# Attention of the first tile: k and q loaded first, values up to five pairs behind; block means as four column tiles; another order of the weight splits

## Chip, cores and metric

One core of a Trainium2 chip runs the whole kernel in one launch. The metric is device time in microseconds (us), the median of several runs. The engines are TensorE (PE; its weight loads are PEld), VectorE (DVE), ScalarE (ACT), GpSimd (POOL) and SyncE (SP), which issues the DMAs. Each engine works through its own list of instructions in order, and semaphores join the lists.

## The reference

Attention over a local window and over block summaries, then two feed-forward layers. Two batches, 8 heads, 768 positions, head size 64; model width 512, inner width 2048; everything is float32.

```python
k_sum = k.reshape(B, H, nb, 32, D).max(axis=3)
v_sum = v.reshape(B, H, nb, 32, D).mean(axis=3)
scores = concat(where(|i - j| < 16, scale * q @ k.T, -1e9), scale * q @ k_sum.T + log(32))
x = softmax(scores) @ concat(v, v_sum)
h = x @ w_in1;  x = (h * cos(h)) @ w_out1
h = x @ w_in2;  out = (h * tanh(softplus(h))) @ w_out2
```

## The kernel before

The 1536 tokens are three tiles of 512. Each tile's attention is cut into 8 "pairs" j (two heads by 256 positions, in NB = 4 blocks of 64 queries). Each layer has 48 steps n: three tiles by 16 chunks of 128 inner columns. A step is `first_product(n)` (h, 12 matmuls of 512 columns), an elementwise chain, and `second_product(n)` (12 more), which trails by two steps in the first layer and by three in the second. Every operand of these products is split into a high and a low part (`_hi`, `_lo`), so each product is made of three.

All order is written out by hand, one list for each engine.

- **Attention of the first tile** (pairs 0 to 7) comes before everything else. For a pair: POOL gathers the keys (`gather_keys`, L386) and the block maxima (`add_maxima`, L398); PE computes `scores(j)` (L500), DVE masks them (`mask_scores`, L798), ACT takes exponentials (L671), DVE normalises (L811), PE transposes (L517), ACT copies that (`copy_probs_t`, L679), PE weighs the values (`weigh_values`, L531), ACT takes the high part of x (`x_hi_part`, L691) and DVE the low part (`x_lo_part`, L821). The loops are at L613 (PE), L722 (ACT), L850 (DVE) and L462 (POOL). `weigh_values(j)` writes one of two PSUM banks and so waits for `x_lo_part(j - 2)` (L537).
- **Block means of v** (`sum_values`, L489): 6 matmuls with 24 stationary columns and 512 moving ones. `copy_vsum` (L687) brings the result to SBUF, and SP sends it from there into the rows of the value tiles by DMA (L331). Every `weigh_values` waits for that.
- **Loads**: SP issues k and q of the four head pairs in turn (L323), then weights of chunks 0 and 1, then waits for the block means. ACT's queue issues v's rows for the block means and the value windows at the same time (L667).
- **First layer, n = 0 to 31**: beside the products the attention of the other 16 pairs runs, one pair for two steps. ACT needs an exponential table for the pair and a sine table for the cosine, and so loads a table twice for two steps (L739, L754). For n < 12 it also takes the high part of the weights of chunk n + 4 (L698), and POOL takes the low parts (`split_in`, `split_out`, L408 and L414) and then the low part of g (`g_lo_part`, L422).
- **Last tile of the first layer, n = 32 to 47**: the weights of the second layer come in, chunk by chunk, and are split; the last splits reach into steps 48 to 51.
- **Second layer** (L654, L762, L879): the chain exponential, clamp, logarithm, exponential goes to and fro between ACT and DVE once a step.

Of the kernel before, what the change touches and what calls it, by code (L numbers as in the profile page):

```python
# [11 lines left out]
ALU = mybir.AluOpType  # L12
# [27 lines left out]
def attention_ffn(nc, q, k, kw, v, vw, w_in1, w_out1, w_in2, w_out2, out):  # L40
    PAIRS = q.shape[0]
# [17 lines left out]
    LAG2 = 3  # L59
    AHEAD = 2  # L60
    EARLY_CHUNKS = 4
    LN = math.log(BLOCK)
    SCALE = 1.0 / math.sqrt(D)
    PAIR = plan(PAIRS)
    assert PAIRS == NT * FIRST and MIX == 2 * (PAIRS - FIRST)

    with ExitStack() as ctx:
# [54 lines left out]
        vsum = place("vsum", [P, DM])[0]  # L122
# [20 lines left out]
        q_early = [early(f"q_early{j}", [P, NB, 2, QB]) for j in range(FIRST)]  # L143
# [3 lines left out]
        probs_t.append(early("probs_t1", [P, NB * P]))  # L147
# [3 lines left out]
        average = early("average", [P, VC, NS])  # L151
# [31 lines left out]
        def probs_t_tile(j):  # L183
            return probs_t[j % 2 if j < FIRST else 0]
# [13 lines left out]
        def vsum_bank(b):  # L198
            return ps[0:NS, 5 if b == 0 else 7, 0:DM]
# [47 lines left out]
        wout_hi_done = sem("wout_hi_done")  # L247
        win_split = sem("win_split")
# [22 lines left out]
        def v_rows_load(eng, b):  # L271
            for i in range(2):
                if b > 0:
                    eng.wait_ge(vsum_mm, b)
                eng.dma_start(v_rows[b][i][:].rearrange("r c d -> r (c d)"), v[b, i]).then_inc(vrow_in[i], 16)


        def vsum_part(b, p, copies):
            return vsum[b * D:b * D + NS, p * P:(p + 1) * P].unsqueeze(1).broadcast_to([NS, copies, P])
# [3 lines left out]
        def _(sp):  # L283
# [5 lines left out]

            def load_q(j):  # L290
                sp.dma_start(q_early[j][:].rearrange("r i h s -> r (i h s)"), q[j]).then_inc(q_in[j], 16)

            def load_keys_q(j):
# [3 lines left out]
                sp.dma_start(q_ring[j % 2][:].rearrange("r i h s -> r (i h s)"), q[j]).then_inc(kq_in[j % 2], 16)  # L297
# [24 lines left out]

            for p in range(NP):  # L323
                load_k(0, p)
                load_q(2 * p)
                load_q(2 * p + 1)
            load_w(0)
            load_w(1)
            sp.wait_ge(vsum_sb, 1)
            for p in range(NP):  # L330
                sp.dma_start(v_early[WIN:KC, 2 * p:2 * p + 2].rearrange("r j i d -> r (j i) d"),  # L331
                             vsum_part(0, p, 2 * NB)).then_inc(vsum_in[p], 16)
            for j in (FIRST, FIRST + 1):
                load_keys_q(j)
                load_v(j)
                load_w(j - FIRST + 2)
            for p in range(NP):
                load_k(1, p)
            v_rows_load(sp, 1)
# [629 lines left out]
```

## Time and profile before

| what | us |
|---|---|
| median of 3 runs (640.1 to 645.44) | 645.01 |
| the profiled execution | 645.1 |
| its span, first to last instruction | 643.0 |
| PE busy in the span | 608.7 (95%) |
| DVE, ACT, POOL busy | 464.3, 308.0, 255.1 |
| mean granted TensorE clock | 0.988 |

A page of the profile gives busy time, a chain of work followed back from the last instruction, and groups of instructions; the trace behind it can be asked for a stretch's instructions in order of time (timeline), for busy time by stretch (windows table) and for waits with what released them. In a timeline, `[1.57 <-DMA v_early<-vsum]` says that the engine sat idle for 1.57 us before the instruction and what ended that.

### The profile page before, as it was taken

How to read it: one execution, taken by the hardware profiler on the slowest of the kernel's cores; microseconds unless marked ns; L12 is line 12 of the kernel's file. 1: busy time of each engine (PE TensorE's matmuls, PEld its weight loads, DVE VectorE, ACT ScalarE, POOL GpSimd, SP SyncE). 2: the span in 40 equal slices, each digit the busy share in tenths (PEclk: the TensorE clock that was granted, in tenths of full speed). 3: DMA queues.
4: the chain of work that ended last, by engine and by line, in shares of the span. 5: the costliest groups of instructions: out<-in, count | busy, mean ns of one | idle time of the engine just before them, and what ended most of it. 6: DMA issues, size and time to landing. Idle time of an engine off the chain costs nothing.

```text
span 643.0 us, 8428 instructions
## 1 busy us (share of the span) xinstructions
PE 608.7 (95%) x3000; PEld 481.4 (75%) x3000; DVE 464.3 (72%) x837; ACT 308.0 (48%) x617; POOL 255.1 (40%) x242
## 2 busy tenths in 40 slices
PE   3989899999999999999999978999999999999986
PEld 3465677778888888888888856777787777777764
DVE  2667787686677666588877678777778877777775
ACT  2565566654766555233333543444454444544442
POOL 4446666662112212148999553222222222222221
PEclk9979899999999999999999999999999999999998
DMA  9899131122111210023222200000010000100001
GB/s 305 258 356 350 48 111 45 44 59 75 45 44 45 69 37 0 17 65 99 98 93 84 70 0 1 0 2 2 0 66 0 1 1 1 67 0 1 0 1 65
DMA packets 29848, 42.22 MB, mean 66 GB/s; under 512 B 10864, under 2 KB 13168, under 8 KB 29808
## 3 DMA queue, kind: packets, MB, share of 16 engines
q1 hardware_dynamic: 28624, 38.55, 18.6%
q10 hardware_dynamic: 1184, 3.15, 1.5%
q8 instruction: 24, 0.39, 0.3%
q14 instruction: 16, 0.13, 0.1%
HBM read 37.36 MB, written 3.15 MB: 63 GB/s over the span
## 4 chain that ended last, share of the span: by engine, by line
PE 41%; issue 31%; POOL 10%; DVE 8%; ACT 6%; DMA 2%; SPq 0%; POOLq 0%; ACTq 0%; DVEq 0%
PE ps L608 18%; POOL g_lo L429 9%; PE ps L569 6%; PE ps L571 6%; PE ps L570 6%; PE ps L513 2%; DMA q_early<-q_dram 2%; PE ps L544 1%; ACT probs L675 1%; PE ps L496 1%; DVE arg L846 1%; PE ps L528 1%; ACT arg L758 1%; ACT L739 1%; ACT L754 1%
## 5 line engine op out<-in xcount | busy, mean ns | idle before, releaser
L569 PE MATMUL ps<-x_hi,win_hi 128*128 128x512 f32 x384 | 154.6, 403 | 0.0
L571 PE MATMUL ps<-x_hi,win_lo 128*128 128x512 f32 x384 | 151.4, 394 | 0.0
L570 PE MATMUL ps<-x_lo,win_hi 128*128 128x512 f32 x384 | 150.7, 392 | 0.0
L429 POOL TENSOR_TENSOR g_lo<-g_raw,g_hi 128x512 fp32r<-128x512 f32 x47 | 60.6, 1288 | 197.3 <-ACT g_hi L708 197.3
L425 POOL TENSOR_TENSOR g_lo<-arg,g_hi 128x512 fp32r<-128x512 f32 x48 | 65.5, 1364 | 120.7 <-ACT g_hi L705 120.7
L774 ACT ACTIVATE tmp_a<-tmp_b,bias_two 128x512 f32<-128x512 f32 x48 | 34.8, 724 | 148.0 <-DVE tmp_b L903 148.0
L886 DVE TENSOR_SCALAR tmp_b<-tmp_b 128x512 f32<-128x512 f32 x48 | 52.1, 1085 | 60.5 <-ACT tmp_b L767 60.5
L758 ACT ACTIVATE arg<-arg,bias_halfpi 128x512 f32<-128x512 f32 x48 | 34.8, 724 | 116.2 <-DVE arg L846 116.1
L571 PEld LDWEIGHTS ps<-x_hi,win_lo 128*128 128x128 f32 x384 | 72.5, 189 | 16.5
L569 PEld LDWEIGHTS ps<-x_hi,win_hi 128*128 128x128 f32 x384 | 72.7, 189 | 16.1
L608 PE MATMUL ps<-wout_hi,g_hi 128*128 128x512 f32 x188 | 75.9, 404 | 9.1 <-POOL g_lo L429 7.9
L570 PEld LDWEIGHTS ps<-x_lo,win_hi 128*128 128x128 f32 x384 | 72.8, 189 | 15.4
L608 PE MATMUL ps<-g_hi,wout_hi 128*128 128x512 f32 x192 | 78.0, 406 | 2.5 <-POOL g_lo L425 2.5
L608 PE MATMUL ps<-g_hi,wout_lo 128*128 128x512 f32 x192 | 76.0, 396 | 0.0
L608 PE MATMUL ps<-g_lo,wout_hi 128*128 128x512 f32 x192 | 75.7, 394 | 0.0
L608 PE MATMUL ps<-wout_lo,g_hi 128*128 128x512 f32 x188 | 74.9, 399 | 0.0
L608 PE MATMUL ps<-wout_hi,g_lo 128*128 128x512 f32 x188 | 74.8, 398 | 0.0
L411 POOL TENSOR_TENSOR win_lo<-win_raw,win_hi 128x512 fp32r<-128x512 f32 x32 | 49.3, 1542 | 37.1 <-ACT win_hi L698 37.1
L834 DVE TENSOR_TENSOR arg<-arg,ps 128x512 f32<-128x512 f32 x48 | 33.0, 687 | 35.4 <-ACT arg L758 35.4
L839 DVE TENSOR_SCALAR turns<-ps 128x512 int32<-128x512 f32 x48 | 33.1, 689 | 32.0 <-PE ps L571 31.8
L608 PEld LDWEIGHTS ps<-wout_hi,g_hi 128*128 128x128 f32 x188 | 35.6, 189 | 24.8 <-issue 9.3
L419 POOL TENSOR_TENSOR wout_lo<-wout_raw,wout_hi 128x512 fp32r<-128x512 f32 x32 | 44.5, 1391 | 2.7
(82 smaller groups left out, 996.1 us busy)
## 6 DMA issues: line engine op xcount, KB each, us to landing
win_raw<-w_in_dram SPq DMA_DIRECT2D x32, 256.0 KB, 3.2
wout_raw<-w_out_dram SPq DMA_DIRECT2D x32, 256.0 KB, 3.6
q_ring<-q_dram SPq DMA_DIRECT2D x16, 256.0 KB, 3.0
k_t<-k_dram SPq DMA_DIRECT2D x8, 400.0 KB, 6.8
keys_ring<-kw_dram SPq DMA_DIRECT2D x16, 192.0 KB, 2.9
v_ring<-vw_dram SPq DMA_DIRECT2D x16, 192.0 KB
out_dram<-result SPq DMA_DIRECT2D x12, 256.0 KB, 2.3
q_early<-q_dram SPq DMA_DIRECT2D x8, 256.0 KB, 13.3
```

The lines of the kernel that those rows point to most:

```text
L411: nc.gpsimd.tensor_tensor(win_lo[c][:], win_raw[c][:], win_hi[c][:].bitcast(F32), ALU.subtract).then_inc(win_split, 1)
L419: nc.gpsimd.tensor_tensor(wout_lo[c][:], wout_raw[c][:], wout_hi[c][:].bitcast(F32), ALU.subtract).then_inc(wout_split, 1)
L425: nc.gpsimd.tensor_tensor(g1_lo[n % 3][:], arg[n % 3][:], g1_hi[n % 2][:].bitcast(F32), ALU.subtract).then_inc(g_lo_done, 1)
L429: nc.gpsimd.tensor_tensor(g2_lo[n % 3][:], g_raw[n % 2][:], g2_hi[n % 3][:].bitcast(F32), ALU.subtract).then_inc(g_lo_done, 1)
L569: nc.tensor.matmul(dst, win_hi[c][:, k, :], x_hi[t][k][:], start=(k == 0), stop=False)
L570: nc.tensor.matmul(dst, win_hi[c][:, k, :], x_lo[t][k][:], start=False, stop=False)
L571: last = nc.tensor.matmul(dst, win_lo[c][:, k, :], x_hi[t][k][:], start=False, stop=(k == KD - 1))
L608: last = nc.tensor.matmul(y_bank[d], stationary, moving, start=(c == 0 and i == 0), stop=(c == C - 1 and i == 2))
L758: nc.scalar.activation(arg[n % 3][:], arg[n % 3][:], ACT.Sin, bias=bias_halfpi[:]).then_inc(cos_ready, 1)
L774: nc.scalar.activation(tmp_a[:], tmp_b[n % 2][:], ACT.Ln, bias=bias_two[:]).then_inc(ln_ready, 1)
L839: link(nc.vector.tensor_scalar(turns[:], h_bank(n), 1.0 / (2.0 * math.pi), 0.25, ALU.mult, ALU.add))
L886: nc.vector.tensor_scalar(e[:], e[:], math.exp(20.0), None, ALU.min).then_inc(dve_step, 1)
```

## The change

- **Loads.** All loads of the start are on SP's queue now: k and q of three head pairs, v's rows, the fourth k and q, value windows 0 to 3, chunk 0. Behind the wait for the block means come their DMAs, value windows 4 to 7 and chunk 1. Queries of the first tile are stored without the zero half of each head pair, so they are half as large.
- **Scores of the first tile**: each of the 4 matmuls becomes two, one for each head, on 64 rows and 64 columns of the array.
- **Block means**: 6 matmuls become 24 of 32 stationary and 128 moving columns, each head pair on its own 32 columns of the array.
- **Values** of pair j are weighed by the list `VALUES` (index i is the loop's step), up to five pairs behind the scores; five tiles hold transposed probabilities instead of two. `sum_values(0)` moves from i = 2 to i = 4, behind the transposes; `scores(9)` and its mask move ahead of the first layer's loop; `first_product(1)` is no longer split up the same way.
- **Keys** are gathered as soon as k is there; only the maxima wait for `ksum_done`.
- **Splits.** POOL takes the high parts of w_in of chunks 0 to 3 (ACT did), all four chunks after its work for the attention. For n < 12, `g_lo_part` goes ahead of the splits. Splits for the second layer start one step earlier, ACT's part of them behind the sine, and ACT takes the high part of w_out, too (POOL did).
- **End.** `first_product(95)` moves ahead of `second_product(91)`.

```diff
+    LAST = 2 * STEPS - 1
+    TURNS = 5
+    VALUES = [(), (), (), (), (), (0,), (1, 2), (3, 4), (5,), (6,), (7,)]
...
@@ block.sync
             for p in range(NP):
                 load_k(0, p)
                 load_q(2 * p)
                 load_q(2 * p + 1)
+                if p == NP - 2:
+                    load_v_rows(0)
+            for j in range(FIRST // 2):
+                load_v_early(j)
             load_w(0)
-            load_w(1)
             sp.wait_ge(vsum_sb, 1)
             for p in range(NP):
                 sp.dma_start(v_early[WIN:KC, 2 * p:2 * p + 2].rearrange("r j i d -> r (j i) d"),
                              vsum_part(0, p, 2 * NB)).then_inc(vsum_in[p], 16)
+            for j in range(FIRST // 2, FIRST):
+                load_v_early(j)
+            load_w(1)
...
@@ block.gpsimd
             def split_in(m):
                 c = m % C
-                pool.wait_ge(win_hi_done, m + 1)
+                if m < EARLY_CHUNKS:
+                    pool.wait_ge(win_in[c], 16)
+                    nc.gpsimd.tensor_scalar(win_hi[c][:], win_raw[c][:], 1.0, 0.0, ALU.mult, ALU.add).then_inc(win_hi_early, 1)
+                    pool.wait_ge(win_hi_early, m + 1)
+                else:
+                    pool.wait_ge(win_hi_done, m + 1 - EARLY_CHUNKS)
...
-            for i in range(FIRST + 4):
-                if i + 2 < FIRST:
-                    gather_keys(i + 2)
-                elif i < FIRST:
-                    add_maxima(i + 2)
-                if i % 2 == 1 and 3 <= i < 3 + 2 * EARLY_CHUNKS:
-                    split_out((i - 3) // 2)
-                if FIRST - 1 <= i < FIRST - 1 + EARLY_CHUNKS:
-                    split_in(i - FIRST + 1)
+            for j in range(2, FIRST + 2):
+                if j < FIRST:
+                    gather_keys(j)
+                add_maxima(j)
+            split_in(0)
+            for m in range(1, EARLY_CHUNKS):
+                split_in(m)
+                split_out(m - 1)
+            split_out(EARLY_CHUNKS - 1)
 
             for n in range(2 * STEPS + 1):
                 j = FIRST + n // 2
                 if n < MIX and n % 2 == 0 and j + 2 < PAIRS:
                     add_maxima(j + 2)
+                if 1 <= n < 2 * STEPS:
+                    g_lo_part(n - 1)
                 if n + EARLY_CHUNKS < C:
                     split_in(n + EARLY_CHUNKS)
                     split_out(n + EARLY_CHUNKS)
-                if 1 <= n < 2 * STEPS:
-                    g_lo_part(n - 1)
-                if MIX + 2 <= n < MIX + 2 + C:
-                    split_in(C + n - MIX - 2)
-                if MIX + LAG1 + 2 <= n < MIX + LAG1 + 2 + C:
-                    split_out(C + n - MIX - LAG1 - 2)
+                if MIX < n <= MIX + C:
+                    split_in(C + n - MIX - 1)
+                if MIX + LAG1 < n <= MIX + LAG1 + C:
+                    split_out(C + n - MIX - LAG1 - 1)
...
@@ block.tensor
-                    last = nc.tensor.matmul(vsum_bank(b), average[:, c, :],
-                                            v_rows[b][c // (VC // 2)][:, c % (VC // 2), :], start=(c == 0), stop=(c == VC - 1))
+                    for p in range(NP):
+                        last = nc.tensor.matmul(vsum_bank(b)[p * BLOCK:(p + 1) * BLOCK, :], average[:, c, :],
+                                                v_rows[b][c // (VC // 2)][:, c % (VC // 2), p * P:(p + 1) * P],
+                                                start=(c == 0), stop=(c == VC - 1))
...
+                    for h in range(2):
+                        rows = slice(h * D, (h + 1) * D)
+                        last = nc.tensor.matmul(s_bank(j)[rows, i, :], q_tile(j)[rows, i, :], keys_tile(j)[rows, i, :],
+                                                start=True, stop=True)
...
-            for i in range(FIRST + 4):
-                if i <= FIRST:
+            for i in range(FIRST + 3):
+                if i <= FIRST + 1:
                     scores(i)
-                if i == 2:
-                    sum_values(0)
                 if 0 <= i - 2 < FIRST:
                     transpose_probs(i - 2)
-                if 0 <= i - 3 < FIRST:
-                    weigh_values(i - 3)
+                if i == 4:
+                    sum_values(0)
+                for j in VALUES[i]:
+                    weigh_values(j)
                 if i == FIRST + 1:
-                    for n in range(2):
-                        first_product(n, 0, 2)
-                if i == FIRST + 3:
-                    for n in range(2):
-                        first_product(n, 2, 3)
+                    first_product(0, 0, 2)
+                if i == FIRST + 2:
+                    first_product(0, 2, 3)
+                    first_product(1, 0, 3)
...
-                if n < 2 * STEPS and not (opens_tile(behind - 1) and behind - 1 > STEPS):
+                if n < LAST and not (opens_tile(behind - 1) and behind - 1 > STEPS):
                     first_product(n)
-                if behind > STEPS and opens_tile(behind):
+                if behind > STEPS and opens_tile(behind) or n == LAST - 1:
                     first_product(n + 1)
...
@@ block.scalar
-                if MIX + 2 <= n:
-                    win_hi_part(C + n - MIX - 2)
...
                 nc.scalar.activation(arg[n % 3][:], arg[n % 3][:], ACT.Sin, bias=bias_halfpi[:]).then_inc(cos_ready, 1)
+                if n > MIX:
+                    win_hi_part(C + n - MIX - 1)
+                if n > MIX + LAG1:
+                    wout_hi_part(C + n - MIX - LAG1 - 1)
...
-                if m < 2:
-                    win_hi_part(2 * C - 2 + m)
+                if m < 1:
+                    win_hi_part(2 * C - 1 + m)
+                if m < 1 + LAG1:
+                    wout_hi_part(2 * C - 1 - LAG1 + m)
...
@@ block.vector
-            for i in range(FIRST + 4):
+            for i in range(FIRST + 3):
                 if i <= FIRST:
                     mask_scores(i)
                 if i + 1 < NP:
                     sum_keys(0, i + 1)
-                if 0 <= i - 1 <= FIRST:
+                if 0 <= i - 1 < FIRST:
                     normalise(i - 1)
-                if 0 <= i - 4 < FIRST:
-                    x_lo_part(i - 4)
+                for j in VALUES[i - 1] if i > 0 else ():
+                    x_lo_part(j)
+            x_lo_part(FIRST - 1)
+            normalise(FIRST)
+            mask_scores(FIRST + 1)
```

## Rows read from the trace of the kernel before

**Rows 1.** Windows table: start:end, length, PE, PEld, DVE, ACT, POOL busy, clock, DMA, GB/s

```profile
80.00:100.00 20.00, 19.46 (x117) 15.45 (x117) 16.08 (x37) 14.43 (x32) 10.80 (x10) 1.00 0.31 89
...
150.00:200.00 50.00, 50.00 (x290) 40.63 (x289) 36.55 (x85) 30.98 (x67) 12.46 (x12) 1.00 0.21 58
...
350.00:400.00 50.00, 44.24 (x189) 34.84 (x188) 35.71 (x44) 22.44 (x36) 26.58 (x22) 1.00 0.08 27
```

**Rows 2.** Timeline of the start: start us, us long, engine, line, operation, output<-inputs

```profile
21.20 0.95 DVE L795 TENSOR_REDUCE ksum<-k_t 128x24 f32<-128x768 f32 x1 [0.74 <-DMA k_t<-k_dram]
...
23.57 0.57 ACT L689 COPY vsum<-ps 24x512 f32<-24x512 f32 x1 [2.06 <-PE ps L496]
...
27.00 0.69 PE L544 MATMUL ps<-probs_t,v_early 120*64 120x64 f32 x16 [1.57 <-DMA v_early<-vsum]
...
43.22 0.80 PE L569 MATMUL ps<-x_hi,win_hi 128*128 128x512 f32 x1
...
55.37 5.33 PE L496 MATMUL ps<-v_rows,average 128*24 128x512 f32 x12
```

**Rows 3.** Timeline of the attention of the first tile, one pair's work on PE and on DVE

```profile
29.75 1.15 PE L513 MATMUL ps<-keys_early,q_early 128*128 128x120 f32 x8
...
30.82 0.65 PE L528 MATMUL ps<-ident,probs 128*120 128x128 f32 x4
...
31.41 0.69 PE L544 MATMUL ps<-probs_t,v_early 120*64 120x64 f32 x16
...
33.21 0.28 DVE L807 CUSTOM_DVE_ANT_0 probs<-ps,mask 128x120 f32<-128x120 f32 x1
...
34.03 0.17 DVE L814 TENSOR_SCALAR rtotal<-total 128x4 f32<-128x4 f32 x1
...
34.44 0.66 DVE L818 TENSOR_TENSOR probs_early<-probs_early,rtotal 128x480 f32<-128x480 f32 x1
...
35.02 0.42 DVE L823 TENSOR_TENSOR x_lo<-ps,x_hi 128x256 fp32r<-128x256 f32 x1
```

**Rows 4.** Timeline: a normalisation that began while POOL worked

```profile
36.03 1.27 POOL L419 TENSOR_TENSOR wout_lo<-wout_raw,wout_hi 128x512 fp32r<-128x512 f32 x1
...
36.16 1.16 DVE L814 TENSOR_SCALAR rtotal<-total 128x4 f32<-128x4 f32 x1
```

**Rows 5.** Windows table, two stretches of two us

```profile
38.00:40.00 2.00, 1.27 (x20) 0.96 (x20) 1.48 (x11) 1.39 (x6) 1.12 (x1) 1.00 0.96 353
...
42.00:44.00 2.00, 2.00 (x20) 1.62 (x19) 0.98 (x3) 1.52 (x4) 1.64 (x2) 0.50 1.06 432
```

**Rows 6.** Timeline of the first layer: cosine on ACT (n = 0, 4, 6), a normalisation

```profile
55.64 0.72 ACT L758 ACTIVATE arg<-arg,bias_halfpi 128x512 f32<-128x512 f32 x1
...
86.37 0.72 ACT L758 ACTIVATE arg<-arg,bias_halfpi 128x512 f32<-128x512 f32 x1
...
88.65 1.48 DVE L818 TENSOR_TENSOR probs<-probs,rtotal 128x480 f32<-128x480 f32 x1
...
100.45 0.72 ACT L758 ACTIVATE arg<-arg,bias_halfpi 128x512 f32<-128x512 f32 x1
```

**Rows 7.** Chain that ended last: second products n = 11 and n = 13

```profile
145.44 2.76 PE ps L608 x12
...
158.65 2.76 PE ps L608 x12
```

**Rows 8.** Timeline at the change to the second layer: PE's waits, DVE beside POOL's splits

```profile
387.29 0.47 PE L608 MATMUL ps<-wout_hi,g_hi 128*128 128x512 f32 x1 [1.13 <-POOL g_lo L429]
...
388.48 1.67 DVE L898 SCALAR_TENSOR_TENSOR g_raw<-g_raw,tmp_a 128x512 f32<-128x512 f32 x1
...
394.99 0.69 DVE L898 SCALAR_TENSOR_TENSOR g_raw<-g_raw,tmp_a 128x512 f32<-128x512 f32 x1
```

**Rows 9.** Timeline of the end: exponential of the last step, PE's next second product

```profile
626.06 0.59 ACT L767 ACTIVATE tmp_b<-ps 128x512 f32<-128x512 f32 x1
...
627.55 0.64 PE L608 MATMUL ps<-wout_hi,g_hi 128*128 128x512 f32 x1 [2.47 <-POOL g_lo L429]
```

More of the change, by code:

```diff
@@ L121, in attention_ffn @@
         ksum = place("ksum", [P, B, NP, NS])[0]
-        vsum = place("vsum", [P, DM])[0]
+        vsum = [place(f"vsum{b}", [P, P])[0] for b in range(B)]
         q_ring = [place(f"q_ring{i}", [P, NB, 2, QB])[0] for i in range(2)]
@@ L141, in early @@
             return a
-        q_early = [early(f"q_early{j}", [P, NB, 2, QB]) for j in range(FIRST)]
+        q_early = [early(f"q_early{j}", [P, NB, QB]) for j in range(FIRST)]
         v_early = early("v_early", [P, FIRST, NB, P])
@@ L146, in attention_ffn @@
         probs_early = early("probs_early", [P, NB, KC])
-        probs_t.append(early("probs_t1", [P, NB * P]))
+        probs_t += [early(f"probs_t{i}", [P, NB * P]) for i in range(1, TURNS)]
         assert spot[0] <= chunk_at[14]
@@ L268, in attention_ffn @@
         block = ctx.enter_context(nc.Block())
[L271 to L275, printed above, removed]
         def vsum_part(b, p, copies):
-            return vsum[b * D:b * D + NS, p * P:(p + 1) * P].unsqueeze(1).broadcast_to([NS, copies, P])
+            return vsum[b][p * BLOCK:p * BLOCK + NS, :].unsqueeze(1).broadcast_to([NS, copies, P])
         @block.sync
@@ L445, in _ @@
             nc.gpsimd.memset(mask[:, 2, WIN - REACH:WIN], MASKED).then_inc(mask_set, 1)
-            gather_keys(0)
-            gather_keys(1)
+            for j in range(2):
+                gather_keys(j)
+            for j in range(2):
+                add_maxima(j)
             link(nc.gpsimd.memset(ident[:], 1.0))
@@ L666, in _ @@
             nc.scalar.preload_act_table(ACT.Exp)
-            v_rows_load(act, 0)
-            for j in range(FIRST):
-                act.dma_start(v_early[0:WIN, j].rearrange("r i d -> r (i d)"), vw[j]).then_inc(v_in[j], 16)
             def exponentials(j):
@@ L728, in _ @@
                     copy_probs_t(i - 2)
-                if 0 <= i - 3 < FIRST:
-                    x_hi_part(i - 3)
-                if FIRST - 1 <= i < FIRST - 1 + EARLY_CHUNKS:
-                    win_hi_part(i - FIRST + 1)
+                for j in VALUES[i]:
+                    x_hi_part(j)
+                if i == FIRST:
+                    exponentials(i)
             act.wait_ge(bias_set, 2)
@@ L849, in _ @@
             dve.wait_ge(mask_set, 2)
-            for i in range(FIRST + 4):
+            for i in range(FIRST + 3):
                 if i <= FIRST:
@@ L952 @@
     arrays = {
[L953 removed]
+        "q1_dram": q_first.reshape(8, 2 * D, NB * QB),
+        "q_dram": q_pairs.reshape(len(pairs) - 8, 2 * D, NB * 2 * QB),
         "k_dram": np.ascontiguousarray(k_rows),
```

87 lines of the change are left out of this document (54 added, 33 removed).

## The prediction

> **What bounds the kernel now.** I read the windows table first, then the timeline of the start, then the chain and the waits. From step 12 of the first layer PE is busy without a gap (150 to 200 us: 50.00 of 50 [rows 1]); two steps take 13.21 us there (145.44 to 158.65 in the chain [rows 7]). An edit that only frees another engine after that point gives nothing, and whatever is won before it arrives at the end unshortened. Before that point PE is not the bound. In 80 to 100 us it is busy for 19.46 of 20 us, yet the cosines of steps 4 and 6 lie 14.08 us apart [rows 1, 6]: the round through ACT (two table loads, exponentials, cosines) and DVE (normalise, low part, argument) takes that long. Earlier still, the first product starts at 43.22 us and the first cosine at 55.64 us [rows 2, 6]; all of this is attention of the first tile and its loads. The last k lands at 21.20 us, and the first weighing of values waits 1.57 us for the block means' DMA [rows 2]. At the change of layers, in 350 to 400 us, PE loses 5.76 of 50 us [rows 1].
>
> So I work out when the first cosine comes, and carry the difference to the end: its round runs on from there (14.08 us for two steps) until PE takes over.
>
> **Loads and block means.** The last k has 3904 KB ahead of it or in it, against 6208 KB on two queues before (three more loads of k at 400 KB, six of q at 128 instead of 256, v's rows 1536, and before 1536 of value windows too). 21.20 us times 3904/6208 is 13.3; as the first transfer needs its start whatever the sizes, I take 14. DVE then runs in order: maxima 0.95 [rows 2], normalise pair 1, mask 3, normalise 2. A mask takes 0.82 us (33.21 to 34.03), a normalisation 1.07 (34.03 to the end of L818 at 35.10), a low part 0.42 [rows 3]. That makes 14 + 0.95 + 1.07 + 0.85 + 1.07 = 17.9; the transpose of pair 2 (0.59, 30.82 to 31.41 [rows 3]) ends at 18.5, and the block means come next on PE.
>
> The means took 5.33 us [rows 2]. 24 quarter-width matmuls stream as many columns in all: 5.33 us if they go one after another, 1.33 if four run side by side. The nearest row is the weighing, whose halves go to the two column halves: 16 instructions in 0.69 us [rows 3]; by its pace of 0.04 us, 48 instructions are 2.0 us. I take 2.0. The copy is priced as before, 0.57, and the way from its end (24.14) to the weighing at 27.00 as before, 2.86 [rows 2]. Weighing pair 0 (0.65) ends at A = 17.9 + 0.6 + 2.0 + 0.57 + 2.86 + 0.65 = 24.6. With 5.33 it is 27.9. If PE is at its lower clock then (0.50 in 42 to 44 us [rows 5]), transpose and means take 2.6 more: 27.2. I take A = 26.
>
> Behind SP's wait for the means now stand value windows 4 to 7 and chunk 1. They cost PE nothing as long as pair 4 is weighed later than their landing and `first_product(1)` later than chunk 1's split on POOL; both come over 8 us after A in what follows.
>
> **The loop with values behind.** Here the change adds a wait. Pair 2 can't be weighed before the low part of pair 0 is taken, as they share a PSUM bank (L537), and the low part stands behind mask and normalisation of the same loop step on DVE. PE has the scores of the next loop step queued behind that weighing, and DVE's next mask waits for those. So from i = 6 on, scores, mask, normalise, low part and weighing follow each other, where in the kernel before PE took 2.27 us for a pair (1.07 + 0.59 + 0.61 [rows 3]) and DVE 2.2. Scores as 8 half matmuls: 0.55 us if the two heads run at once, 2.1 if not (1.07 before); I take 0.9. Step 6: 0.9 + 0.85 + 1.07 + 0.42 + 0.65 + 0.1 for the hand-overs = 4.0. Step 7 has a second low part: 4.5. Step 8 has one on the path, but its mask waits for a transpose behind the scores (0.6): 4.6. Step 9 up to the first product: 0.9 + 0.6 + 0.65 = 2.15. Sum 15.25.
>
> POOL now splits chunks 1 to 3 in one go, from about A + 6 on (its high part of w_in is new work there). A normalisation beside POOL's work is slower: its first instruction took 1.16 us beside a split instead of 0.17 [rows 4, 3], its last 1.48 instead of 0.66 [rows 6, 3]. That is up to 1.8 us for each of the normalisations of pairs 6 and 7: 0 to 3.6, and I take 2.0. The first product starts at 26 + 15.25 + 2.0 = 43.25, as before (43.22). What the loads gain, the loop gives back.
>
> **To the first cosine.** Before, this took 12.42 us (43.22 to 55.64) for 21 matmuls of the two first products, a weighing, the scores of pair 9 (1.07), their mask (0.85), exponentials and the argument. Scores and mask are done ahead now, so 10.5 remain. PE's clock was at its lower level in 42 to 44 us, after PE had been idle for 0.73 of 2 us in 38 to 40 [rows 5]. If it stays at the upper one, up to 2 us more go; if only the scores leave the path, 11.3 remain. With 10.5 the cosine starts at 53.75, 1.9 us earlier.
>
> **First layer.** POOL's low part of g ahead of the splits removes a wait of the second products, but PE isn't the bound there. POOL does the same instructions for two steps, DVE's collisions with them stay, and the rounds stay at 14.08: 0. Were the collisions gone, PE's 13.21 would rule: 0.87 for two steps, about five times, 4.4.
>
> **Change of layers.** With splits one step earlier and the high part of w_out on ACT, POOL's splits reach into three steps of the second layer's chain, not four. PE waited 1.13 us for the low part of g at 387.29, and in the step behind that L898 still took 1.67 instead of 0.69 us beside the last split [rows 8]. Without the last of these steps about 1.1 us is saved. ACT gets two more copies of some 0.6 us ahead of its first exponentials; later copies are fewer on POOL. Between -0.5 and +2.2; I take 1.0. In steps 32 to 47 ACT's copies behind the sine are hidden by PE, which has no gap in the first layer's later part [rows 1]; uncovered they would cost 0.6 a step.
>
> **End.** The last exponential starts at 626.06, when PE has already been idle since 625.08 (2.47 before 627.55 [rows 9]), so `first_product(95)` is not what it waits for. Moving it ahead gives 0.
>
> **Sum.** 1.9 + 0 + 1.0 + 0 = 2.9 us off. The profiled execution took 645.1 (span 643.0 and 2.1 around it), as the median of 645.01. 645.1 - 2.9 = 642.2; I say 642.
>
> **Rivals.**
> - The start gains in full. The loop meets no split and PE keeps its clock: A = 24.6, first product 24.6 + 15.25 = 39.85, cosine 8.5 us later at 48.35, 7.3 earlier: 645.1 - 7.3 - 1.0 = 636.8. For it: the clock in 38 to 40 us was still 1.00 [rows 5]. Against: POOL has 11 us of splits in a row there.
> - The rounds of the first layer get rid of the collisions: 642.2 - 4.4 = 637.8. Against: POOL's work for two steps is the same.
> - The two heads' scores don't run at once. Four times 1.2 us in the loop and 1 before A, 5.8: cosine at 59.5, 3.9 late, 645.1 + 3.9 - 1.0 = 648.0. No row shows halves of rows side by side. The Trainium skill, TensorEngine Tiling (Array Packing), Restrictions and Gotchas, says that different row tiles can't access one PSUM bank at the same time; here both heads write one bank, so by that rule this rival is what happens, while the page's Tiling Modes let different tiles run in parallel. By the column halves of the weighing (0.69 us [rows 3]) I hold the overlap for likelier.
> - Slower: PE falls to its lower clock in the loop from A on, since it waits there for DVE most of the time. Four scores (0.9 each), four weighings (0.65) and two transposes (0.6) take twice as long, 7.4 us, and the 21 matmuls 2.3 more than I took: first product at 50.65, cosine at 63.45, 7.8 late, 651.9. It decides from 2.9 us of lengthening on. For it: the fall after 38 to 40 us [rows 5]. Against: at half pace PE idles less, and may rise again.
>
> **Chances.** Forecast 0.44, start in full 0.20, rounds 0.10, scores one by one 0.13, lower clock 0.13. The range of 635 to 650 takes in the forecast with its unknown costs and the first three rivals; half of the lower clock's case and the tails are left out. The forecast's own range is 639 to 646. A measurement of this kernel tells about 1% (6.5 us) from no change. Below 638.6 lie the first rival and most of the second, 0.30; above 651.5 about half of the fourth and a tail, 0.10; between them 0.60.
>
> **What would show it.** The last k should land at about 14 us (DVE's fourth maxima) and the first weighing end near 26. If scores, mask, normalise, low part and weighing of i = 6 to 8 follow each other without overlap, 4 to 5 us a step, the loop is right. The first matmul of a first product should start at 43 (40 to 48), the first cosine at 54 (48 to 60), and the rounds stay at 14.1. At the change of layers the wait of 1.13 should be gone. It is wrong if the block means come much later than 21 us, if a chunk's weights land after PE wants them, or if PE has gaps from step 12 on.

## The result, and the profile after

The change makes the kernel slower by a little: 647.93 us median (642.59 to 651.9, 20 executions) against 643.40 for the kernel before (639.37 to 647.37, 20 executions); ratio 1.0067, 95% interval 1.0041 to 1.0093. The forecast was 642, or 0.995. The profiled execution of the changed kernel took 651.9 us, span 649.8, mean granted clock 0.976; it was the longest of its 20.

The kernel before's own time goes with the clock that PE is granted (e12 below shows where): in the last series 8 of 23 executions took 639.40 to 640.15 us at a mean granted clock of 0.993 to 0.996 and the other 15 took 643.02 to 646.84 at 0.985 to 0.989; its profiled execution (645.1 at 0.988) is one of the longer ones.

First the windows table of the changed kernel, for the stretches of [rows 1] (start:end, length, PE, PEld, DVE, ACT, POOL busy, clock, DMA share, GB/s):

```profile
80.00:100.00 20.00, 20.00 (x114) 16.51 (x113) 18.38 (x38) 10.85 (x21) 13.80 (x13) 1.00 0.37 110
150.00:200.00 50.00, 50.00 (x294) 40.83 (x293) 36.41 (x88) 32.12 (x67) 11.57 (x12) 1.00 0.17 47
350.00:400.00 50.00, 46.01 (x186) 36.32 (x186) 35.56 (x45) 24.19 (x41) 24.18 (x18) 0.93 0.13 37
```

In 150 to 200 us PE is busy without a gap, as before, so what the start gives or takes is carried on from there, as the prediction had it. In 350 to 400 us the table differs again (clock 0.93 instead of 1.00). I follow the differences by three marks in every kernel: the sine of step 16 (start and first rounds), the first exponential of step 53 (last tile of the first layer, change of layers) and that of step 95 (then only the end is left). The changed kernel against the one before: 3.88 us late at step 16, 5.33 at 53, 5.28 at 95, 6.8 at the end. So 3.9 us are lost at the start, 1.45 between steps 16 and 53, and 1.5 at the end.

The start in the timeline of the changed kernel, answering [rows 2, 3, 6]:

```profile
15.73 0.95 DVE L830 TENSOR_REDUCE ksum<-k_t 128x24 f32<-128x768 f32 x1 [3.21 <-DMA k_t<-k_dram]
...
21.59 2.75 PE L519 MATMUL ps<-v_rows,average 128*32 128x128 f32 x48
24.27 1.04 PE L543 MATMUL ps<-keys_early,q_early 64*64 64x120 f32 x16
...
27.58 1.12 PE L574 MATMUL ps<-probs_t,v_early 120*64 120x64 f32 x16 [1.69 <-DMA v_early<-vsum]
28.64 1.87 PE L543 MATMUL ps<-keys_early,q_early 64*64 64x120 f32 x16
...
32.92 0.69 PE L574 MATMUL ps<-probs_t,v_early 120*64 120x64 f32 x16 [0.96 <-DVE x_lo L858]
...
36.77 0.82 DVE L853 TENSOR_TENSOR probs<-probs,rtotal 128x480 f32<-128x480 f32 x1
37.51 0.74 DVE L858 TENSOR_TENSOR x_lo<-ps,x_hi 128x256 fp32r<-128x256 f32 x2
38.06 1.98 PE L574 MATMUL ps<-probs_t,v_early 120*64 120x64 f32 x32 [2.91 <-DVE x_lo L858]
...
45.74 1.12 PE L574 MATMUL ps<-probs_t,v_early 120*64 120x64 f32 x16 [3.58 <-DVE x_lo L858]
...
50.69 0.80 PE L599 MATMUL ps<-x_hi,win_hi 128*128 128x512 f32 x1
...
60.56 0.72 ACT L787 ACTIVATE arg<-arg,bias_halfpi 128x512 f32<-128x512 f32 x1 [0.76 <-DVE arg L881]
```

k lands 5.5 us sooner, as it should. Then, from the third weighing on (32.92), PE waits for a low part of x, which DVE takes only after the next pair's mask and normalisation (36.77, 37.51, 38.06), and for long stretches PE runs at half pace: the same scores take 1.04 us at 24.27 and 1.87 at 28.64. Its clock in three windows of that stretch (answers [rows 5]); it was back at 1.00 in 32 to 36 us:

```profile
28.00:30.00 2.00, 2.00 (x28) 1.88 (x26) 0.00 (x0) 0.37 (x1) 0.00 (x0) 0.50 0.65 144
38.00:40.00 2.00, 1.94 (x33) 1.85 (x33) 0.25 (x1) 0.37 (x1) 1.85 (x3) 0.50 1.11 333
46.00:48.00 2.00, 2.00 (x21) 1.88 (x19) 0.42 (x1) 1.10 (x6) 1.92 (x3) 0.50 0.99 398
```

One round of the late first layer, DVE and POOL side by side, with the sines that enclose it (the first line is from an earlier round, with POOL idle):

```profile
203.56 0.69 DVE L879 SCALAR_TENSOR_TENSOR arg<-turns,arg 128x512 f32<-128x512 int32 x1
...
339.73 0.72 ACT L787 ACTIVATE arg<-arg,bias_halfpi 128x512 f32<-128x512 f32 x1 [3.60 <-DVE arg L881]
...
341.05 1.30 POOL L428 TENSOR_TENSOR win_lo<-win_raw,win_hi 128x512 fp32r<-128x512 f32 x1 [1.63 <-ACT win_hi L724]
...
341.81 0.69 DVE L877 SCALAR_TENSOR_TENSOR arg<-turns,ps 128x512 f32<-128x512 int32 x1
...
342.31 1.29 POOL L439 TENSOR_TENSOR wout_lo<-wout_raw,wout_hi 128x512 fp32r<-128x512 f32 x1
342.54 1.62 DVE L879 SCALAR_TENSOR_TENSOR arg<-turns,arg 128x512 f32<-128x512 int32 x1
343.56 1.74 POOL L445 TENSOR_TENSOR g_lo<-arg,g_hi 128x512 fp32r<-128x512 f32 x1
344.19 1.40 DVE L881 TENSOR_SCALAR arg<-arg 128x512 f32<-128x512 f32 x1
345.62 0.72 ACT L787 ACTIVATE arg<-arg,bias_halfpi 128x512 f32<-128x512 f32 x1 [3.61 <-DVE arg L881]
```

From sine to sine it is 5.89 us; in steps 36 to 47 of the kernel before it was 5.50. L879 takes 1.62 us beside POOL's `wout_lo`, L881 1.40 beside `g_lo`; with POOL idle, at 203.56 and 204.29, they take 0.69 and 0.43. In the kernel before the same two instructions (L844, L846 there) read:

```profile
342.20 0.78 DVE L844 SCALAR_TENSOR_TENSOR arg<-turns,arg 128x512 f32<-128x512 int32 x1
...
343.02 1.41 DVE L846 TENSOR_SCALAR arg<-arg 128x512 f32<-128x512 f32 x1
```

So the long step at L881 is not new; what the change added is L879's 1.62 in place of 0.78.

And the end, answering [rows 9]: both of the last long waits cost 2.46 us, and the matmuls behind the second one run at half pace (0.62 us, 0.43 apart; 0.39, 0.23 apart before the wait).

```profile
632.82 0.50 PE L638 MATMUL ps<-wout_hi,g_hi 128*128 128x512 f32 x1 [2.46 <-POOL g_lo L449]
...
638.35 0.62 PE L638 MATMUL ps<-wout_hi,g_hi 128*128 128x512 f32 x1 [2.46 <-POOL g_lo L449]
```

### The profile page after: what moved, and what is told of

It is laid out like the page before. It is cut to its first block, busy times and chain, and to the rows that moved or that the text cites. A ratio compares the mean times of both kernels' runs of the same rounds, so it can differ in the third digit from the quotient of the medians.

```text
span 649.8 us, 8697 instructions
## 1 busy us (share of the span) xinstructions
PE 609.5 (94%) x3136; PEld 490.7 (76%) x3136; DVE 467.9 (72%) x837; ACT 312.1 (48%) x629; POOL 243.8 (38%) x230
## 2 busy tenths in 40 slices
DMA packets 29849, 41.18 MB, mean 63 GB/s; under 512 B 10864, under 2 KB 14192, under 8 KB 29808
## 4 chain that ended last, share of the span: by engine, by line
PE 34%; issue 32%; DVE 16%; POOL 9%; ACT 6%; DMA 2%; SPq 1%; POOLq 0%; ACTq 0%; DVEq 0%
PE ps L638 13%; POOL g_lo L449 9%; PE ps L599 5%; PE ps L601 5%; PE ps L600 4%; DVE arg L879 4%; DVE arg L881 3%; PE ps L574 2%; PE ps L538 2%; DVE arg L877 2%; ACT arg L787 2%; DVE turns L874 2%; DMA k_t<-k_dram 1%; PE ps L558 1%; ACT probs L701 1%
## 5 line engine op out<-in xcount | busy, mean ns | idle before, releaser
L445 POOL TENSOR_TENSOR g_lo<-arg,g_hi 128x512 fp32r<-128x512 f32 x48 | 69.6, 1451 | 127.7 <-ACT g_hi L736 127.7
L428 POOL TENSOR_TENSOR win_lo<-win_raw,win_hi 128x512 fp32r<-128x512 f32 x32 | 43.3, 1354 | 42.7 <-ACT win_hi L724 42.4
L879 DVE SCALAR_TENSOR_TENSOR arg<-turns,arg 128x512 f32<-128x512 int32 x48 | 49.4, 1028 | 1.6
```

The lines of the kernel that those rows point to most:

```text
L428: nc.gpsimd.tensor_tensor(win_lo[c][:], win_raw[c][:], win_hi[c][:].bitcast(F32), ALU.subtract).then_inc(win_split, 1)
L445: nc.gpsimd.tensor_tensor(g1_lo[n % 3][:], arg[n % 3][:], g1_hi[n % 2][:].bitcast(F32), ALU.subtract).then_inc(g_lo_done, 1)
L879: link(nc.vector.scalar_tensor_tensor(out=r[:], in0=turns[:], scalar=-PI2_LO, in1=r[:], op0=ALU.mult, op1=ALU.add))
```

## The experiments

"Start" is the sine of step 16 against the kernel before's profiled execution, "late" the way from there to the first exponential of step 53 against before (224.71 us), "end" the way from the exponential of step 95 to the end; all three from the profiled execution. Each ratio is to the kernel before on the same chip, over all executions, so it needn't be that of the two medians: the share of the kernel before's executions under 641 us enters it (6 of 20 beside the changed kernel, 7 of 35 beside e1 to e5, 6 of 30 beside e6 to e9, 8 of 23 beside e11 to e13).

| run | median | ratio (95%) | first product at | start | late | end |
|---|---|---|---|---|---|---|
| before | 643.4 to 644.9 | 1 | 43.22 | 0 | 0 | 16.94 |
| after | 647.93 | 1.0067 (1.0041 to 1.0093) | 50.69 | +3.88 | +1.45 | 18.46 |
| e1_late_as_before | 645.89 | 1.0026 (1.0003 to 1.005) | 47.87 | +0.75 | 0.00 | 16.98 |
| e5_start_alone | 645.08 | 1.0030 (1.0004 to 1.0056) | 45.00 | -0.23 | -0.02 | 17.00 |
| e2_copies_ahead | 645.33 | 1.0009 (0.9982 to 1.0036) | 47.53 | -1.45 | -1.97 | 16.93 |
| e3_low_first | 645.05 | 1.0015 (0.9993 to 1.0037) | 44.47 | -2.45 | +1.48 | 18.44 |
| e6_ahead_low | 641.17 | 0.9962 (0.9941 to 0.9983) | 43.90 | -1.37 | -1.97 | 18.42 |
| e7_ring_ahead | 638.42 | 0.9914 (0.9885 to 0.9944) | 38.07 | -6.04 | -1.97 | 18.52 |
| e8_before_ahead | 643.44 | 0.9994 (0.9962 to 1.0026) | 41.18 | -5.60 | -1.97 | 18.46 |
| e9_warm | 645.57 | 1.0022 (0.9999 to 1.0045) | 45.37 | -2.69 | +1.48 | 18.46 |
| e11_pool_later | 648.30 | 1.0090 (1.0051 to 1.0128) | 48.03 | -0.98 | +2.39 | 18.45 |
| e12_before_fill | 641.97 | 1.0002 (0.9972 to 1.0033) | 42.64 | -4.21 | 0.00 | 16.94 |
| e13_end_fill | 636.95 | 0.9909 (0.9882 to 0.9936) | 38.23 | -5.85 | -1.94 | 16.95 |

"Late" repeats to 0.03 us wherever the code of that part is the same (five kernels at -1.94 to -1.97, three at 0.00 to -0.02, three at +1.45 to +1.48). "Start" does not: five kernels with the same start have their first product at 45.00, 47.53, 47.87, 48.03 and 50.69.

**The late splits undone (e1), and the end undone too (e5).** In e1 ACT and POOL split the second layer's weights as before; in e5 `first_product(95)` moves back as well, so that only the start is changed.

```diff
-                if MIX < n <= MIX + C:
-                    split_in(C + n - MIX - 1)
...
+                if MIX + 2 <= n < MIX + 2 + C:
+                    split_in(C + n - MIX - 2)
...
-                if n < LAST and not (opens_tile(behind - 1) and behind - 1 > STEPS):
+                if n < 2 * STEPS and not (opens_tile(behind - 1) and behind - 1 > STEPS):
```

> The changed kernel with the splits of the second layer's weights as in the kernel before (ACT's copy of w_in ahead of the sine, one step later; the high part of w_out on POOL); all else as changed. Theory (collisions): ACT's two copies behind the sine let POOL's w_out low part and low part of g fall on DVE's third and fourth argument instructions; with the old order the cosines of steps 37 to 47 are 5.50 us apart again, not 5.88, which gives 4.1 us; the change of layers loses the 2.5 it had gained. Net -1.6 us against the changed kernel: about 646.3, ratio to before 1.0045. Rival (the late part of the first layer is not the cause, only carried delay): the distances stay at 5.88 or the total does not move in that stretch.

> The changed kernel with the second layer's splits and the end as in the kernel before, so only the new start and POOL's order in the first layer remain. Theory: the start costs 3.9 us by the cosines of steps 16 to 31, and nothing behind it differs from the kernel before: 647.3, ratio 1.006. If the 1.5 us that the profiled end was longer came from moving the first product of step 95, this is 1.5 us below the run with only the splits undone; if it was the clock's chance, the two agree. Rival (the start is no loss on average, one profile was unlucky): ratio 1.000.

Both late terms vanish (0.00 and -0.02), and with the start alone the kernel comes out 0.3% slower (the interval begins at 1.0004), half of the 0.6% that I had expected from the one profile with 3.88 us; e5's own profile has a start of -0.23. The end took 17 us with either order of the last products, so the order costs nothing, as predicted. An end of e1, in which the clock falls behind the first of the two waits:

```profile
628.21 0.80 PE L638 MATMUL ps<-wout_hi,g_hi 128*128 128x512 f32 x1 [2.47 <-POOL g_lo L449]
...
633.74 0.50 PE L638 MATMUL ps<-wout_hi,g_hi 128*128 128x512 f32 x1 [0.96 <-POOL g_lo L449]
```

**The copies ahead of the sine (e2).** ACT takes the high parts behind the high part of g and ahead of the sine; w_out's splits come one step later.

```diff
+                if n > MIX:
+                    win_hi_part(C + n - MIX - 1)
+                if n > MIX + LAG1 + 1:
+                    wout_hi_part(C + n - MIX - LAG1 - 2)
...
                 nc.scalar.activation(arg[n % 3][:], arg[n % 3][:], ACT.Sin, bias=bias_halfpi[:]).then_inc(cos_ready, 1)
-                if n > MIX:
-                    win_hi_part(C + n - MIX - 1)
-                if n > MIX + LAG1:
-                    wout_hi_part(C + n - MIX - LAG1 - 1)
...
```

> The changed kernel with ACT's two copies ahead of the sine instead of behind it (that of w_out one step later, so that its load is there); POOL does no high parts, as changed. Theory (order, not amount): cosines of steps 37 to 47 are 5.50 us apart, and most of the change of layers' gain (2.5 us) stays: 4 us less than the changed kernel, 644, ratio 1.001. Rival (amount: two copies on ACT are too much for its round): 5.8 to 5.9 us stay, ratio 1.0067.

The period (from sine to sine) is 5.50 us again and "late" goes from +1.45 to -1.97; the ratio of 1.0009 is that expected (1.001). The timeline of e2 shows why: `g_lo` comes first on POOL, `win_lo` stands beside L881, and `wout_lo` beside the sine, where DVE has nothing to do.

```profile
339.72 1.30 POOL L445 TENSOR_TENSOR g_lo<-arg,g_hi 128x512 fp32r<-128x512 f32 x1 [1.06 <-ACT g_hi L736]
...
340.75 0.81 DVE L879 SCALAR_TENSOR_TENSOR arg<-turns,arg 128x512 f32<-128x512 int32 x1
340.97 1.74 POOL L428 TENSOR_TENSOR win_lo<-win_raw,win_hi 128x512 fp32r<-128x512 f32 x1
341.60 1.40 DVE L881 TENSOR_SCALAR arg<-arg 128x512 f32<-128x512 f32 x1
342.68 1.48 POOL L439 TENSOR_TENSOR wout_lo<-wout_raw,wout_hi 128x512 fp32r<-128x512 f32 x1
343.04 0.72 ACT L791 ACTIVATE arg<-arg,bias_halfpi 128x512 f32<-128x512 f32 x1 [2.35 <-DVE arg L881]
```

**POOL later, ACT as changed (e11).** POOL's late splits move one step back; ACT's copies stay behind the sine (the diff is the first two pairs of lines of e1's and the same for `split_out`).

> The changed kernel with one edit: POOL takes the late splits one loop step later, so behind the low part of g; ACT's copies stay behind the sine as in the change. Theory (the 5.88 us of steps 36 to 47 come from POOL's low part of w_out standing beside DVE's two-operand step of the argument, 1.62 us instead of 0.8): period back to 5.50, exponential 53 no later against sine 16 than before, ratio some 0.4 % under the changed kernel's 1.0067. Rival (ACT's copies between the sine and the high part of g set the period): it stays 5.88, ratio as the changed kernel's.

My theory's number was missed: the period is 5.67 us (62.36 us for steps 36 to 47), neither 5.50 nor 5.88, and the change of layers lost what it had won. The timeline shows a third arrangement:

```profile
341.20 0.62 ACT L736 CAST g_hi<-arg 128x512 fp32r<-128x512 f32 x1
341.62 0.69 DVE L877 SCALAR_TENSOR_TENSOR arg<-turns,ps 128x512 f32<-128x512 int32 x1
341.89 1.29 POOL L445 TENSOR_TENSOR g_lo<-arg,g_hi 128x512 fp32r<-128x512 f32 x1 [1.24 <-ACT g_hi L736]
342.34 1.39 DVE L879 SCALAR_TENSOR_TENSOR arg<-turns,arg 128x512 f32<-128x512 int32 x1
```

ACT's copies hold up the high part of g by 0.2 us, and now `g_lo` is what L879 meets. So the loss is the meeting of L879 with whatever POOL does then (1.62, 1.39, 0.81 us in the changed kernel, e11 and e2 go with 5.88, 5.67, 5.50 a step, while L881 takes 1.40 to 1.41 in all three), and ACT's order counts because it sets when POOL starts. At 5.50 PE is the bound: 24 matmuls 0.23 us apart.

**The low part of x first (e3).** On DVE, `x_lo_part` moves ahead of the next pair's mask and normalisation.

```diff
             for i in range(FIRST + 3):
+                for j in VALUES[i - 1] if i > 0 else ():
+                    x_lo_part(j)
                 if i <= FIRST:
                     mask_scores(i)
...
-                for j in VALUES[i - 1] if i > 0 else ():
-                    x_lo_part(j)
```

> The changed kernel with one move on DVE: in the attention of the first tile the low parts of x that a loop step owes are taken before the step's mask and normalisation, not behind them. Theory (the loop through scores, mask, normalisation, low part and weighing costs the start): PE's waits for the low part (10.2 us in all) vanish but for some tenths, the first product starts at 44 to 46 us instead of 50.7 and the first cosine at 54 to 56 instead of 60.6: 5 us less, 643, ratio 0.999. Rival (lower clock and collisions with POOL's splits set the pace): first product at 48 to 50, total down by at most 2 us.

The waits for `x_lo` are gone, and the first product (44.47) and the first cosine (54.51) come when expected. The median is 2.9 us under the changed kernel's, where I had expected 5. PE now waits for something else: the q of pair 8, which SP issues behind its wait for the block means.

```profile
31.51 1.15 PE L574 MATMUL ps<-probs_t,v_early 120*64 120x64 f32 x32
36.38 2.06 PE L538 MATMUL ps<-keys_ring,q_ring 128*128 128x120 f32 x8 [3.72 <-DMA q_ring<-q_dram]
```

**Both, then the ring loads ahead (e6, e7).** e6 joins e2 and e3. e7 also issues keys and q of pairs 8 and 9 ahead of SP's wait:

```diff
             load_w(0)
+            for j in (FIRST, FIRST + 1):
+                load_keys_q(j)
             sp.wait_ge(vsum_sb, 1)
...
             for j in (FIRST, FIRST + 1):
-                load_keys_q(j)
                 load_v(j)
```

> The changed kernel with both single repairs: ACT's late copies of the weights ahead of the sine, and on DVE the low part of x ahead of the next pair's mask and normalisation. Theory (start and layer change are separate terms that add): first sine about 1 us earlier than before (54.5), sine 16 about 2.4 us earlier, another 2 us won between sine 16 and exponential 53, nothing lost at the end, since both kernels without copies behind the sine lost nothing there: 4.4 us in all, ratio 0.993 (0.991 to 0.996). Rival (the 1.5 us at the end of the changed kernel come from the new order of the last products): 2.9 us, ratio 0.9955.

> The run before with the key and q loads of pairs 8 and 9 issued ahead of SP's wait for the block means instead of behind it. Theory (with the low parts early, the next bound is that wait in SP's queue: the eighth scores waited 3.72 us for a q transfer issued at 30.8): the scores of pair 8 start near 33 instead of 36.4, and the first product and all behind it come 2.5 to 3.5 us earlier than in the run before: ratio 0.988 to 0.990. Rival (the DMA engines are full from 32 on, so the weights only come later instead): first product within 0.7 us of the run before, same ratio as it.

e6 came out at 0.9962, next to the rival's 0.9955, but not by the rival's cause: e1 has the new order of the last products and an end of 16.98 us. Its start was won less fully (-1.37), and the end took 18.42 us, so the end isn't bound up with copies behind the sine, as I had thought. e7 came near its theory (0.9914, expected 0.988 to 0.990; the median 2.75 us under e6's): pair 8's scores start at 31.41, the first product 5.83 us earlier than in e6's profile, the clock stays at 1.00 until 52 us, and its six executions lie within 0.7 us (637.91 to 638.61). Against the six executions of the kernel before under 641 us in that series (639.49 to 640.32) e7 is only 1.5 us shorter in mean: by this comparison most of its 0.9% is that the fall of the clock in the start no longer comes.

```profile
31.41 1.15 PE L539 MATMUL ps<-keys_ring,q_ring 128*128 128x120 f32 x8
...
38.07 0.50 PE L600 MATMUL ps<-x_hi,win_hi 128*128 128x512 f32 x1
```

**PE kept busy in the changed start (e9).** 52 products of the identity with itself, into a bank that nothing reads yet, ahead of the weighings of steps 5 to 8.

```diff
+                for r in range({5: 10, 6: 8, 7: 12, 8: 22}.get(i, 0)):
+                    nc.tensor.matmul(ps[:, 4, 0:P], ident[:], ident[:], start=True, stop=True)
                 for j in VALUES[i]:
                     weigh_values(j)
```

> The changed kernel with 52 products of the identity with itself (into a bank that nothing reads yet) on TensorE, 10, 8, 12 and 22 ahead of the weighings of steps 5 to 8 of the start, where it waited 1.0 to 3.6 us: the clock should be granted in full there. Theory A (the start is late because its work ran at the lower clock): first product near 45 instead of 50.7 and at nearly the same time in each run, ratio 1.002. Theory B (it is late because each weighing waits for the low part of x, queued on DVE behind the next pair's mask and normalisation): the rounds still take about 4 us each and the waits for x_lo shrink by no more than the filler takes up; the first product gains the 0 to 2.5 us by which lower-clock runs differ, ratio 1.004 to 1.006.

```profile
38.00:40.00 2.00, 2.00 (x20) 2.00 (x20) 1.93 (x11) 0.40 (x1) 1.92 (x3) 1.00 1.10 265
```

Theory A's first product (45.37) and ratio (1.0022) came; its "nearly the same time in each run" did not show in the executions (643.64 to 647.43). The granted clock was 1.00 in every window from 20 to 54 us. A filler product took 0.24 us, so the filler outlasted two of the waits: from weighing to weighing 5.31 and 7.51 us against 4.06 and 6.80 in e5, 1.96 together. Without that the first product would be at 43.4, an estimate by this sum. The waits that theory B names are there, too: they are filled, not shortened.

**The kernel before with the late half alone (e8), or kept busy (e12).** e8 gives the kernel before e2's order of the late splits. e12 puts 5 and 12 such filler products ahead of the transposes of loop steps 8 and 9.

> The kernel before with the late half of the change alone, in the repaired order (the high parts of the second layer's w_out on ACT, copies ahead of the sine, POOL's splits one or two steps earlier). Theory (the layer change gains alone what it gained in the run with the copies ahead): start as before, period of steps 36 to 47 stays 5.50, exponential 53 comes 2.0 us earlier against sine 16: ratio 0.997. Rival (the gain needs the changed start): ratio 1.000.

> The kernel before with 17 products of the identity with itself on TensorE (5 and 12, ahead of the transposes of loop steps 8 and 9, where it waited 0.7 and 1.6 us). Theory (the kernel before takes 639.5 to 640 us or 645 us by whether TensorE falls to its lower clock at 40 us of the start): granted clock 1.00 in 36 to 48 us, first product at 41 to 42 instead of 43.2 and its matmuls at full pace, all runs at 639 to 641, ratio 0.993. Rival (the two values come from something else, the transfers for instance): both values stay, ratio 1.000.

e8's "late" is -1.97, to the digit that of e2; but its end took 1.5 us more, and its ratio (0.9994, 0.9962 to 1.0026) can't show what is left of 0.5 us. Its profiled execution is one without the fall of the clock in the start: first product at 41.18, against 43.22 in one with it. In e12 the clock stayed at 1.00 through the start, where [rows 5] show 0.50:

```profile
42.00:44.00 2.00, 2.00 (x23) 1.69 (x23) 0.42 (x1) 1.48 (x3) 1.92 (x3) 1.00 1.03 421
```

Eleven of its 12 executions took 640.52 to 642.71 us, one 646.65: they lie between the short and the long ones of the kernel before, as the filler (2.94 us at 38.71) outlasted a wait of 1.6. The expected 639 to 641 us and 0.993 were not reached: the median fell by 2.2 us, and the ratio of 1.0002 (0.9972 to 1.0033) doesn't settle that as a gain.

**The end kept busy (e13).** e7 with 9 extra products, which nothing reads, ahead of each of the second products of steps 93 and 94.

```diff
+                for r in range(9 if 2 * STEPS - 3 <= behind < 2 * STEPS - 1 else 0):
+                    nc.tensor.matmul(ps[:, 4, 0:T], win_hi[C - 1][:, 0, :], x_hi[NT - 1][0][:], start=True, stop=True)
                 if behind >= STEPS:
                     second_product(behind)
```

> The changed kernel with copies ahead of the sine, low parts first and the ring loads ahead (638.42 us), and 9 extra products, whose results nothing reads, ahead of each of the second products of steps 93 and 94, in the 2.46 us that TensorE waits there for the low part of g. Theory (a fall of the clock behind these waits sets whether the last second products lie on the path at half pace): granted clock 1.00 there, and 17.0 us instead of 18.5 from the last step's exponential to the end: 636.9, ratio 0.989. Rival (the end is bound by the chain through DVE and ACT whatever the clock): as without the filler, 18.5 us and 0.9914; if the filler outlasts the waits, later.

The clock no longer fell there (the matmul at 625.21 and all behind it at full pace), the end took 16.95 us, and the median is 636.95, 1.47 under e7's and the lowest of the study. Its ratio is no lower than e7's; the kernel before had more short executions beside it (8 of 23 against 6 of 30), so the ratios leave the gain over e7 open.

```profile
622.56 2.23 PE L691 MATMUL ps<-x_hi,win_hi 128*128 128x512 f32 x9
625.21 0.50 PE L639 MATMUL ps<-wout_hi,g_hi 128*128 128x512 f32 x1 [0.42 <-POOL g_lo L450]
```

## Why the prediction was wrong

Its sum was 2.9 us off, made against 645.1. By the marks above it came to about +0.4 (start, mean of the five kernels with the changed start) +1.45 (late) +1.5 (end) = 3.4 on; the measured median is 2.8 over 645.1. The rest of the distance to 1.0067 is that the kernel before's median over 20 executions is 643.4, 1.7 under its profiled execution.

Three steps of the prediction failed. The largest is that ACT's copies behind the sine are "hidden by PE" in steps 32 to 47: put at nothing, it cost 4.2 us. The second is the forecast's assumption that PE keeps its clock in the loop of the start: -1.9 us taken, +0.4 measured (-2.69 in e9, where the clock was kept up). The third is the end, put at nothing: 1.5 us. The change of layers gave 1.6 more than taken. That the total fell near the third rival's 648.0 is luck, as its cause did not occur, and so is the 651.9 of the profiled execution beside the fourth rival's 651.9: its first cosine came at 60.56, not 63.45, and the rest was made up by the late steps and the end.

- **Loads and A: right in kind, late by 1.7 us.** The last k landed at 15.73, not 14, block means took 2.75, not 2.0, at the pace that PE still has there (1.52 for the same 48 later, at 59.56); I had priced them from the row at 55 us, while those of the start took 7.25 us in the kernel before (from 16.28). The first weighing ended at 28.7 in the profiled execution, at 26.0 in e5: forecast 26, bounds 24.6 to 27.9.
- **The heads' scores: right.** 16 half matmuls take 1.04 us at full clock, the 8 full ones before took 1.15 [rows 3]; they run at once. By the rule of the Trainium skill (TensorEngine Tiling (Array Packing), Restrictions and Gotchas) that different row tiles can't access one PSUM bank at the same time, they would have taken about twice that; the measured 1.04 us differs from the page and decides, and the third rival fell.
- **The loop: right at the upper clock; the clock did not hold.** Scores, mask, normalisation, low part and weighing do follow each other, and e3 shows that the place of the low part on DVE sets the round. At full clock A (26.5 in e9) and the first product (43.4 with the filler's surplus taken off, an estimate) are those of the forecast, 26 and 43.25. In the changed kernel itself PE runs at 0.50 for long stretches behind its waits, in each of the five profiles with this start, and the first product comes at 45.0 to 50.7 (mean 47.8): at 45.00 in e5, where the clock fell only at 38 us, at 50.69 in the changed kernel's own profile, where it fell at 28. This is the fourth rival (50.65 there), to which I gave 0.13. I argued that PE "idles less" at half pace; it waited 3.58 us before the weighing at 45.74 all the same.
- **What I didn't see in the queues.** SP's wait for the block means holds up the loads of pairs 8 and 9, too; I named value windows and chunk 1 behind it, and not these. It shows in full once the low parts are out of the way (3.72 us in e3; 0.65 in e5), and is worth 0.5%, from e6 to e7.
- **POOL's collisions in the loop: as bounded.** 1.09 us for the first instruction of a normalisation at 35.43, 1.59 for the last at 43.67, instead of 0.17 and 0.66: 1.85 in all, 2.0 taken.
- **To the first cosine: 9.6 to 10.0 us, 10.5 taken.** Rounds of the first layer: from the sine of step 0 to that of step 16 109.35 to 112.71 us in the five (mean 110.8), 112.28 before, and 110.62 in e8 and e12, which have the code of before and no fall of the clock in the start. So POOL's new order gave nothing, as taken; why the five differ among each other isn't settled.
- **Steps 32 to 47: wrong by 4.2 us.** "Hidden by PE" failed. I priced ACT's copies, which are hidden, and not what they release: POOL starts all three of its low parts in a row at 341.05, and `wout_lo` now meets L879, which takes 1.62 us instead of 0.78 (L881 was as long before). The round through DVE and ACT is then 5.88 us, longer than PE's 5.50, eleven times from step 36 to 47. The Trainium skill, SBUF — State Buffer, section "SBUF: two separate sides", says that VectorE and GpSimd share a port pair by an exclusive lock, for VectorE's instructions with two SBUF inputs and its 2-port modes. The rows agree: L877, with an input from PSUM, takes 0.69 us at 341.81 while POOL's `win_lo` runs (341.05 to 342.35), and L879, with both inputs from SBUF, takes 1.62 beside `wout_lo` and 0.69 with POOL idle.
- **Change of layers: -1.0 taken, -2.6 measured** (first exponential of step 48 to that of step 53: 31.12 us, 33.76 before), although the clock was at 0.50 from 380 to 386 us. The wait of 1.13 us [rows 8] is gone. I had counted on one shorter step; four are shorter (49 to 52, by 0.45, 0.9, 0.8 and 1.4 us) and step 48 is 0.9 longer.
- **End: 0 taken, 1.5 measured.** Moving `first_product(95)` did nothing, as argued (e1 17.0 with it, e5 17.0 without). What differs is behind which wait of 2.46 us the clock falls. Where it falls behind the first, the slowed matmuls use up the next wait (0.96 us left in e1); where it falls behind the second, they lie on the path. e13, without a fall, has an end of 16.95, so the fall is the cause. Why it comes at the one or the other isn't settled: it came late in seven of the eight profiled kernels with changed late splits that had no filler at the end, and in none of the four others (before, e1, e5, e12).

## What to carry to other kernels

When a copy is moved to where its own engine has room, ask what it releases and what that meets: the price of the move here was on DVE, two engines further on. A list that makes an engine wait for each of its neighbours in turn costs TensorE twice, once for the wait and once for the pace after it; putting the small result that frees a buffer ahead of the next round's long work, and the next round's loads ahead of a queue's wait, with the copies put back ahead of the sine, brought the kernel to 0.991, below the 0.995 forecast for the change. Profile one start several times before explaining its microseconds.

## What the runs showed that I had not expected

- The time of a whole kernel can go with one fall of TensorE's clock: 639.4 to 640.2 and 643.0 to 646.8 us before in the last series; in the two series ahead of it 11 of 65 lie between, at 641.3 to 642.9. Work that nobody needs, put into the waits, removes the fall (1.00 instead of 0.50 in 42 to 44 us) and, but for one execution of 12, the long executions.
- A clock of 1.00 in the first windows of a profile may not be one: in the changed kernel's, the 16 score records take 1.87 us at 18.76 and 1.04 at 24.27 with a clock column of 1.00 at both. In e11 the column does follow the pace: 1.04 at 9.79, then 1.87 at 18.42, where it shows 0.50. So go by the time of a known matmul there.
- 48 matmul records of 32 stationary columns by 128 took 1.52 us in place of 5.33 for 12 of 24 by 512 [rows 2], 3.5 times as fast; but of the 3.8 us saved at 55 us, none shows in the rounds around it (mean 110.8, against 110.62 in e8 and e12).
